# Pooled attention sums by pairs of heads, in one product of 144 columns

## The edit

The transposed pooled probabilities of an even and an odd unit are kept side by side in `pdT`, and at odd visits v one product of 144 columns makes the sums of units v-3 and v-2 (`attend_pair`); the two halves of its result that are wanted are copied out one after the other at that visit. At even visits there are no sums. Places in `pO` and the waits follow from that. The band scores `e_rows` lose their dimension of two, and the first band read of a half waits until the row probabilities of the half before are made. `to_scale` lies elsewhere. Units below 16 keep their way.

```diff
--- before.py
+++ after.py
@@ -172,11 +172,10 @@
         vd_f = sb("vd_f", [KC, 2, 2, POOL, D], F32, a)
         vd_s = sb("vd_sum", [KC, 2, 2, 2, D], F32, a)
         prob_d = sb("prob_d", [DQ, SD], F32, a)
-        pdT = sb("pdT", [KC, 2, DQ], F32, a)
+        pdT = sb("pdT", [KC, 2, 2, DQ], F32, a)
         ident = sb("ident", [P, P], F32, a)
-        e_rows = sb("e_rows", [P, 2, TB, 2 * NR], F32, a)
+        e_rows = sb("e_rows", [P, TB, 2 * NR], F32, a)
         st = sb("stats", [TQ, 16], F32, a)
-        to_scale = sb("to_scale", [TQ, NJ + 1], F32, a)
         a.close()
 
         z = ExitStack()
@@ -199,7 +198,8 @@
                 self.t_loc = outs[0:KW, 0:HALF]
                 self.t_dwn = outs[0:KC, HALF:HALF + 2 * DQ]
                 self.outs, self.o_down = outs, o_down
-                self.pooled = lambda new: outs[:, HALF + 2 * DQ * new:HALF + DQ + 2 * DQ * new]
+                self.pair_t = outs[0:KC, 0:2 * DQ]
+                self.pair_out = outs[:, 2 * DQ:4 * DQ].rearrange("p (h q) -> p h q", h=2)
                 self.prob, self.prob_d, self.pT, self.pdT = prob, prob_d, pT, pdT
                 self.neg_max, self.padded = (scores[0:TQ, n:n + NJ + 1] for n in (STATS, STATS + NJ + 1))
                 self.bias, self.total, self.rcp = (st[:, n:n + NJ + 1] for n in range(0, 3 * (NJ + 1), NJ + 1))
@@ -212,7 +212,7 @@
             return ring[0:partitions, at[0] - columns:at[0]]
 
         st_odd = piece(TQ, 16)
-        works = [Work(pS, pO, prob[:], prob_d[:], pT[:], pdT[:], st[:], o_down[:]),
+        works = [Work(pS, pO, prob[:], prob_d[:], pT[:], pdT[:, :, 0, :], st[:], o_down[:]),
                  Work(pY[:, 2], pY[:, 3], piece(TQ, NJ * KW).rearrange("p (j k) -> p j k", k=KW), piece(DQ, SD),
                       piece(KW, HALF), piece(KC, 2 * DQ).rearrange("p (c q) -> p c q", c=2), st_odd, piece(P, DQ))]
 
@@ -225,6 +225,7 @@
         o_ups += [o_up_last[:, 0], o_up_last[:, 1]]
         l_mask = piece(P, 2 * EDGES * NR).rearrange("p (s t r) -> p s t r", s=2, r=NR)
         row_max, row_sum, row_rcp = (piece(P, 2 * TB) for _ in range(3))
+        to_scale = piece(TQ, NJ + 1)
 
         def o_up(par, c):
 
@@ -450,8 +451,10 @@
                 def read_band(w):
                     n, half, par, batch, u = w
                     sp.wait_ge(bands_stored, 16 * (n - NEW) + 16)
+                    if u == 0 and half > 2:
+                        sp.wait_ge(row_probs, half - 2)
                     own = u % 2 * NR
-                    sp.dma_start(e_rows[u // 2 * NB:(u // 2 + 1) * NB, par, :, own:own + NR],
+                    sp.dma_start(e_rows[u // 2 * NB:(u // 2 + 1) * NB, :, own:own + NR],
                                  bands[par, u].rearrange("(b i x) -> b i x", i=TB, x=BAND)[:, :, 0:NR]).then_inc(bands_read, 16)
 
                 def load_windows(h):
@@ -612,7 +615,8 @@
                         pe.transpose(o.t_loc[:, k * TQ:(k + 1) * TQ], o.prob[:, k, :], ident[0:TQ, 0:TQ])
                     else:
                         c = k - NJ
-                        last = pe.transpose(o.t_dwn[:, c * DQ:(c + 1) * DQ], o.prob_d[:, c * KC:(c + 1) * KC],
+                        turned = o.pair_t if by_rows(n) else o.t_dwn
+                        last = pe.transpose(turned[:, c * DQ:(c + 1) * DQ], o.prob_d[:, c * KC:(c + 1) * KC],
                                             ident[0:DQ, 0:DQ])
                         if c == 1:
                             last.then_inc(transposed, 1)
@@ -625,24 +629,34 @@
                     if k == 0:
                         pe.wait_ge(pT_copied, n + 1)
                         pe.wait_ge(vd_summed, m + 1)
-                        if not by_rows(n):
-                            pe.wait_ge(v_loaded[buf], 16 * NJ * (half * (H // 4) + u // 4 + 1))
+                        pe.wait_ge(v_loaded[buf], 16 * NJ * (half * (H // 4) + u // 4 + 1))
                     if k < 2 and startup(n):
                         pe.matmul(o.outs[:, 0:HALF].rearrange("p (a r) -> p a r", r=POOL),
                                   vd_s[:, buf, k].rearrange("p h d -> p (h d)"),
                                   o.pdT[:, k, :].unsqueeze(2).to_broadcast([KC, DQ, POOL]),
                                   start=k == 0, stop=False, skip_group_check=True)
                     elif k < 2:
-                        last = pe.matmul(o.pooled(by_rows(n)), vd_s[:, buf, k].rearrange("p h d -> p (h d)"),
+                        last = pe.matmul(o.outs[:, HALF:HALF + DQ], vd_s[:, buf, k].rearrange("p h d -> p (h d)"),
                                          o.pdT[:, k, :], start=k == 0, stop=k == 1, skip_group_check=True)
-                        if k == 1 and by_rows(n):
-                            last.then_inc(attended, 1)
-                    elif not by_rows(n):
+                    else:
                         j = k - 2
                         last = pe.matmul(o.outs[:, j * TQ:(j + 1) * TQ], v_f[:, buf, j].rearrange("p h d -> p (h d)"),
                                          o.pT[:, j * TQ:(j + 1) * TQ], start=False, stop=True, skip_group_check=True)
                         if k == SUMS - 1:
                             last.then_inc(attended, 1)
+
+                def attend_pair(w):
+
+                    n, half, par, batch, u = w
+                    buf, m = slots(n, half, u)
+                    pe.wait_ge(pT_copied, n + 2)
+                    pe.wait_ge(vd_summed, m + 1)
+                    if n > NEW:
+                        pe.wait_ge(o_copied, n - H)
+                    for k in range(2):
+                        last = pe.matmul(work(n).pair_out, vd_s[:, buf, k].rearrange("p h d -> p (h d)"), pdT[:, k],
+                                         start=k == 0, stop=k == 1, skip_group_check=True)
+                    last.then_inc(attended, 2)
 
                 def trans_unit(w):
                     for k in range(TRANSPOSES if w else 0):
@@ -692,20 +706,22 @@
                     for v, at in zip(now, places):
                         if (u, k) in turns(t):
                             done = v if k > at else v - 1
-                            pe.wait_ge(o_copied, min(prepared(t)[0] * H + done - 2, HALVES * H - 1) - H + 1)
+                            pe.wait_ge(o_copied, min(prepared(t)[0] * H + done - 3 + done % 2, HALVES * H - 1) - H + 1)
                             pe.wait_ge(pT_copied, min(prepared(t)[0] * H + done, HALVES * H))
                             turn(t, turns(t)[u, k])
                         if k != at:
                             continue
-                        if w := unit(h, v - 2):
+                        w, turning = unit(h, v - 3), unit(h, v - 1)
+                        if w or turning:
                             bank_placed(t, u, k)
-                            if w[0] > NEW:
-                                pe.wait_ge(o_copied, w[0] - H)
-                            attend_unit(w)
-                        if w := unit(h, v - 1):
-                            if not unit(h, v - 2):
-                                bank_placed(t, u, k)
-                            trans_unit(w)
+                        if w and v % 2:
+                            attend_pair(w)
+                        elif w and w[0] >= NEW:
+                            pe.wait_ge(o_copied, w[0] - H + 1)
+                        if turning:
+                            if turning[0] > NEW:
+                                pe.wait_ge(pT_copied, turning[0])
+                            trans_unit(turning)
                         score_unit(unit(h, v))
 
                 def up1(t, par, f, c, fill=False):
@@ -860,7 +876,7 @@
                     o = work(n)
                     sc.wait_ge(transposed, n + 1)
                     if by_rows(n):
-                        copy(o.pdT, o.t_dwn.rearrange("p (c q) -> p c q", c=2)).then_inc(pT_copied, 1)
+                        copy(pdT[:, :, w[4] % 2, :], o.pair_t.rearrange("p (c q) -> p c q", c=2)).then_inc(pT_copied, 1)
                         return
                     copy(o.pdT, o.t_dwn.rearrange("p (c q) -> p c q", c=2))
                     copy(o.pT, o.t_loc).then_inc(pT_copied, 1)
@@ -874,7 +890,7 @@
                         copy(x1[mine, par, 0, u // 2, :], o.outs[mine, 0:HALF]).then_inc(x_rounded, 1)
                         return
                     if by_rows(n):
-                        copy(o_up(par, u // 2)[mine, :], o.pooled(True)[mine, :]).then_inc(o_copied, 1)
+                        copy(o_up(par, u // 2)[mine, :], o.pair_out[mine, u % 2, :]).then_inc(o_copied, 1)
                         return
                     sc.wait_ge(x_summed, n)
                     copy(o.o_down[mine, :], o.outs[mine, HALF:HALF + DQ]).then_inc(o_copied, 1)
@@ -958,7 +974,7 @@
 
                 def row_exps(t, h):
                     sc.wait_ge(row_shifted, t)
-                    sc.activation(e_rows[:, h[1]], e_rows[:, h[1]], ACT.Exp, scale=SCALE).then_inc(row_exped, 1)
```

(12 more changed lines are left out.)

## The program it belongs to

```python
# q, k, v: (4, 8, 576, 64); attention, then two dense layers over 4 * 576 = 2304 tokens
q_d = q.reshape(B, H, 144, 4, D).mean(axis=3)        # k_d and v_d likewise
out_d = sm_attn(q_d, k_d, v_d)                       # softmax over 144 pooled keys
out_up = np.repeat(out_d, 4, axis=2)
mask = np.abs(pos[:, None] - pos[None, :]) < 4       # a band of 7 keys
scores = np.where(mask, scale * np.matmul(q, k.transpose(0, 1, 3, 2)), -1e9)
out_local = np.matmul(softmax(scores), v)
x = rearrange(out_up + out_local)                    # (2304, 512)
h = x @ w_in                                         # (2304, 2048)
x = (h * sigmoid(h)) @ w_out                         # (2304, 512), first layer
h = x @ w2_in
r = np.maximum(h, 0.0)
out = (s * (r * r) + b) @ w2_out                     # second layer
```

## The kernel as it stood

| | |
|---|---|
| median of three runs | 948.04 us |
| the profiled execution's own time | 947.6 us |
| its span | 945.8 us |
| TensorE matmul busy | 930.4 us (98%) |
| TensorE weight load busy | 861.1 us (91%) |
| GpSimd busy | 458.8 us (49%) |
| VectorE busy | 439.6 us (46%) |
| ScalarE busy | 372.6 us (39%) |
| granted TensorE clock, mean | 0.995 |

### One profiled run, no edit

One profiled execution on the slowest core, in us unless ns is written; L12 is line 12 of the kernel. 1 busy time (PEld: TensorE's weight loads), 2 busy tenths in 40 slices (PEclk: granted clock), 3 DMA queues, 4 the chain that ended last, 5 costly groups with the idle time before them and its releaser, 6 DMA issues.

```text
span 945.8 us, 15807 instructions
## 1 busy us (share of the span) xinstructions
PE 930.4 (98%) x6071; PEld 861.1 (91%) x6071; DVE 439.6 (46%) x909; ACT 372.6 (39%) x999; POOL 458.8 (49%) x444
## 2 busy tenths in 40 slices
PE   8999999899999999999999999999999999999998
PEld 8899999799999999999999988888888888888897
DVE  5577436637557476475564652233224222422232
ACT  5666443434543534445345642232224222322332
POOL 6777457948778587686662222222222222222222
PEclk9999999999999999999999999999999999999999
DMA  6655353343342432533006530011002000100000
GB/s 170 194 150 171 84 144 88 85 112 78 73 122 62 109 87 67 130 71 69 29 1 214 163 120 1 0 43 47 1 1 89 0 0 0 67 0 0 27 19 22
DMA packets 87170, 68.75 MB, mean 73 GB/s; under 512 B 38720, under 2 KB 73024, under 8 KB 87104
## 3 DMA queue, kind: packets, MB, share of 16 engines
q1 hardware_dynamic: 87104, 67.86, 27.0%
HBM read 52.76 MB, written 15.08 MB: 72 GB/s over the span
## 4 chain that ended last, share of the span: by engine, by line
PE 87%; DVE 4%; POOL 3%; issue 2%; ACT 2%; DMA 1%; SPq 0%; ACTq 0%; POOLq 0%; DVEq 0%
PE pH L799 21%; PE pY L814 21%; PE pH L742 17%; PE pY L747 16%; PE pS L590 3%; PE pO L636 2%; PE pS L593 1%; POOL weighted L1504 1%; DVE w_in_hl L318 1%; PE pO L642 1%; POOL g_hl L318 1%; DVE w_out_hl L318 1%; PE pO L615 1%; ACT w_in_hl L838 1%; PE pO L674 1%
## 5 line engine op out<-in xcount | busy, mean ns | idle before, releaser
L318 POOL TENSOR_TENSOR g_hl<-act,g_hl 128x288 fp32r<-128x288 f32 (+2 forms) x208 | 200.3, 963 | 453.0 <-ACT g_hl L838 452.8
L747 PE MATMUL pY<-g_hl,w_out_hl 128*128 128x288 f32 x1536 | 236.4, 298 | 1.8 <-POOL g_hl L318 1.8
L742 PE MATMUL pH<-x_hl,w_in_hl 128*128 128x288 f32 x1518 | 230.4, 299 | 4.0 <-POOL x_hl L318 2.9
L742 PEld LDWEIGHTS pH<-x_hl,w_in_hl 128*128 128x128 f32 x1518 | 211.2, 190 | 4.5 <-issue 4.3
L747 PEld LDWEIGHTS pY<-g_hl,w_out_hl 128*128 128x128 f32 x1536 | 211.8, 188 | 2.3 <-POOL g_hl L318 2.2
L799 PE MATMUL pH<-x_hl,w_in_hl 128*128 128x512 f32 (+1 forms) x960 | 208.4, 368 | 0.0
L814 PE MATMUL pY<-w_out_hl,g_hl 128*128 128x512 f32 x864 | 207.8, 390 | 0.0
L799 PEld LDWEIGHTS pH<-x_hl,w_in_hl 128*128 128x128 f32 x960 | 169.0, 188 | 31.0
L814 PEld LDWEIGHTS pY<-w_out_hl,g_hl 128*128 128x128 f32 x864 | 161.2, 188 | 33.1 <-POOL g_hl L318 0.3
L1391 DVE TENSOR_TENSOR act<-act 128x512 f32<-128x512 f32 (+1 forms) x80 | 55.5, 694 | 270.6 <-ACT act L1074 270.6
L838 ACT ACTIVATE g_hl<-act 128x288 fp32r<-128x288 f32 (+2 forms) x208 | 104.0, 500 | 184.2 <-DVE act L1393 103.7
(11 more groups left out here) (139 smaller groups left out, 782.9 us busy)
## 6 DMA issues: line engine op xcount, KB each, us to landing
qk_f<-qk SPq DMA_DIRECT2D x32, 292.0 KB, 3.3
vd_f<-vp SPq DMA_DIRECT2D x64, 144.0 KB
stage_in<-w_in SPq DMA_DIRECT2D x32, 256.0 KB, 2.9
stage_out<-w_out SPq DMA_DIRECT2D x32, 256.0 KB, 3.0
v_loc<-vp SPq DMA_DIRECT2D x24, 240.0 KB, 5.0
score_bands<-act SPq DMA_DIRECT2D x48, 114.8 KB, 2.6
qk_f<-qk SPq DMA_DIRECT2D x64, 72.0 KB, 2.9
x_scratch<-y_sb SPq DMA_DIRECT2D x8, 576.0 KB, 4.0
```

The lines of the kernel that those rows point to most:

```text
L318: eng.tensor_tensor(lo, full, hi.bitcast(F32), ALU.subtract).then_inc(signal, 1)
L742: last = pe.matmul(pH[:, f % 2, 0:T1], w_in[:, wp, c, f * P:(f + 1) * P], x1[:, par, mp, c, :], start=c + n == 0, stop=c == C - 1 and n == 2)
L747: last = pe.matmul(pY[:, c, 0:T1], w_out[:, wp, f, c * P:(c + 1) * P], g_hl[:, f % RING, mp, 0:T1], start=f + n == 0, stop=f == NF - 1 and ...
```

## On the chip

Change in run time: -0.52%.

The kernel after takes 943.26 us (median of 12 executions, 940.86 to 945.57) beside 947.83 us for the kernel before on the same chip: ratio 0.9948 (95% interval 0.9937 to 0.9960). That is 4.6 us less by the two medians and 4.9 us by the ratio. The forecast was 941.0 us, range 938.5 to 944.5.

A forecast was written before the change was run, and what follows sets the result against it. TensorE was taken to bound the kernel where the change acts. Savings of 7.8 us by busy time or 7.2 us by starts, with some given back, became 7.0 us off: 941.0 us, 8 in 10 between 938.5 and 944.5.

The forecast's parts named there:

- That TensorE bounds this stretch: First-layer tiles that also carry later heads' attention: TensorE's matmuls busy nearly throughout, so every small matmul lengthens the run.
- The saving per pair: Pooled sums of two heads, by starts: 0.80 us before, 0.50 us after, saving 0.30 us, 7.2 us in all.
- The spacing of the wide matmuls: Start-to-start interval of the 144-column matmuls, put at 120 to 130 ns; the 288-column ones start 133 ns apart.
- The prediction's other sum, by busy time over count: Pooled sums: a pair 1.15 us before, 0.83 us after, saving 0.32 us, 7.8 us in all.
- What is given back: Shorter visits leave the ScalarE, VectorE and GpSimd chain less time before the next large matmuls; some gain is lost.
- its lower sum: The estimate for the pooled sums by matmul starts: 0.30 us a pair, 7.2 us in all.
- the waits for the sums of v: TensorE's 1.3 us of waits; part may go, as a pair's even head is summed one visit later.
- The way to the other side: Held band read delays band store, score copy, pooled scores: 1.5 us TensorE wait in six tiles, 950 us; slower 0.05.
- ScalarE's two copies in one visit: At odd visits ScalarE copies two heads out, 0.22 us more at once, with most of a slot to spare.

## Afterwards

### Why the prediction was right in mechanism and range, and 2 us off in size

**The cause.** The gain is the merging of the two products, and no other part of the change brought any. With two units' sums in the same places but made by separate products of 72 columns the kernel took 950.42 us; with one product of 144 columns 943.26 us; the kernel before takes 947.83 us. In a tile with nothing but steady work (four pairs) these are 62.64, 61.22 and 62.38 us, to some hundredths in each repetition. Four narrow matmuls take 0.40 us behind a large one and eight in a series 0.85 us; four wide ones 0.49 us. Making the wide product twice added 1.95 us to such a tile, 0.49 us a pair.

**Why it is so.** In a series of narrow matmuls each later one follows after (0.85 - 0.40)/4 = 0.11 us, though only 72 columns stream. The transposes stream 72 columns too, with 72 weight columns in place of 128, and stand 0.12/2 = 0.06 us apart. The two matmuls of the pooled scores stream 144 columns with 72 weight columns and start 0.12 us apart (at 309.64 and 309.76 us in the first profile of the kernel after), as far as the wide ones of the pair product with their 128. So the 128 weight columns set the pace of the narrow product, and the 144 columns that stream set that of the wide one, which takes hardly longer at 0.12 us with twice the columns. The narrow product pays for its weight columns eight times a pair instead of four. This is read from the spacing of four shapes; no run changed the weight columns alone. The Trainium skill, "TensorE: Matmul & The Clock Gate", section "LDWEIGHTS (loading the stationary operand)", puts the nanoseconds of a weight load at its columns divided by 1.2, which gives an estimate of 107 ns for 128 columns; the 0.11 us here agrees.

**That TensorE bounds this stretch, so that every small matmul there costs its time: right.** Every change of the sums showed in full in the steady tiles, up and down: -1.16 us from before to after, +1.42 us with the products narrow again, +1.95 us with the wide one made twice.

**The saving per pair: right.** Forecast 0.30 us from start to start, measured 0.29 us, so 7.0 us for 24 pairs. The spacing of the wide matmuls, put at 120 to 130 ns after that of the large ones, came to 122 ns. The prediction's other sum, by busy time over count, gave 0.32 us by luck: it priced a wide matmul at 207 ns after the pooled scores, where its own busy time is 169 ns. With that it would have promised 8 x 144 - 4 x 169 = 476 ns a pair, 11.4 us. The Trainium skill, "Perfetto Trace Analysis", section "Identifying the Most-Contended Engine", warns that matmul busy time is no good measure of how close a kernel is to the roofline, as pipelined instructions look smaller in the trace. The same matmul of 144 columns shows it here, at 169 ns of busy time and 122 ns from start to start.

**What is given back: mis-sized.** The prediction said that a shorter visit leaves the chain over ScalarE, VectorE and GpSimd less time, but put only 0.2 us for it: 7.2 us by its lower sum, 7.0 us in the forecast. Measured were 4.6 us by the medians of the first timing and 5.7 us by the second. Three things stand between:
- The last tile of the first layer, which has no attention at all, took 53.05 and 52.94 us in place of 52.06 and 52.13: 0.8 to 1.0 us longer. ScalarE waited 1.7 us for the second layer's first weights where it had waited 0.4 us. It went so in all three profiles of kernels with steady tiles of 61.2 us (1.4 to 1.7 us) and in none of the other five; why the load took longer then isn't known. TensorE's own waits in the tile grew by 0.2 to 0.4 us only. Kernels without that wait also had last tiles of 53.2 and 53.4 us, one of them with nothing of the change but the single band buffer. So that the change itself costs this is likely, but not shown.
- In the first two tiles with pairs, VectorE hadn't made the probabilities at four of the even visits: the sums, which had covered 0.17 us each time, now stand elsewhere. With 0.4 us more for `g_hl` and 0.25 us for `x_hl`, this took the place of the waits for the sums of v, which the prediction had rightly said would shrink. All in all TensorE waited 0.1 us more than before in the first pair of profiles and 0.7 us more in the second. Tiles 1 to 6 together saved 7.3 and 7.0 us, but 1.3 and 1.7 us of that is clock (next point); 6.1 and 5.2 us is left of the expected 7.0. About 1 us of this difference is in no single wait and stays open.
- The low clock around the 2.9 us wait at the end of tile 1, which both kernels have, lasts longer in some executions than in others: it cost 3.0 and 3.4 us in the profiles of the kernel before, 1.7 us in both of the kernel after. So the profiles flatter the change. Between the first and the last tile boundary they differ by 6.3 and 6.1 us; over all timed executions the mean clocks leave only 0.4 us for this term. With that in place of the 1.3 and 1.7 us, 5.4 and 4.8 us (an estimate) is left, and the timings show 4.6 to 5.7.

**The way to the other side: its wait came, its cost didn't.** The prediction's strongest way to a slower kernel was that the first band read of a half, now held for the row probabilities, would hold up stores and loads behind it and cost 1.5 us a tile. SyncE does wait for the row probabilities, five times, 10.7 us in all. With that buffer and wait alone the kernel took 947.25 us, ratio 0.9995 (0.9984 to 1.0006), and its steady tiles were as before. With both buffers kept and no such wait the kernel with pairs had the same steady tile, 61.22 us. So what stands behind the wait holds up nothing that TensorE needs in these tiles.

**ScalarE's two copies in one visit, 0.22 us more at once: no cost seen,** as the prediction had it. TensorE waits for neither in the steady tiles of any of these kernels.

### What to carry to other kernels

When two small products share their weights, make them one. Here each had 72 columns under 128 weight columns, and the second half was nearly free (0.49 us for 288 columns in four instructions, against 0.85 us in eight). Price a small matmul from the start of its series to the start of the next group, not by busy time over count, and check the total over one steady tile, which repeats to 0.03 us where whole executions of one kernel spread by up to 5.6 us. Then look at the tiles that aren't steady, at the ramp and behind the last piece of the changed work: what was lost there, in part to a load and to a chain of other engines, took back 1.3 to 2.4 of 7 us.

### What else the runs showed

Grouping the same small work in one visit isn't free: four narrow matmuls behind a large one cost 0.40 us, four more right behind them 0.45 us. The first of a series is followed after 0.07 us, as its weights are loaded while the large matmul before it runs, and the later ones after 0.11 us; one series in place of two has one cheap first matmul fewer.

The granted clock fell to one half (1.2 of 2.4 GHz) between 0.9 us ahead of the end of TensorE's 2.9 us wait and 2.2 us behind it, in all eight profiles, and the clock lacked 1.7 or 3.4 us there, never between. That wait thus cost 4.6 to 6.3 us, about as much as the whole change brought in.
